# A two-layer FFN inside a fused attention, FFN and top-1 expert kernel: 512-token chunks whose hidden blocks go straight into the second product

## The diff under test

The FFN takes three chunks of 512 tokens. A hidden block (12 matmuls of 512 columns) is no longer kept for the chunk: with two buffers for it, its four token tiles are multiplied by its rows of w_out at once, into four PSUM banks (4 to 7) that accumulate over the 16 blocks. TensorE's order is hidden block n + 1, then the second product of block n. The tiles of x2 of a chunk are saved by ScalarE (even) and VectorE (odd), and their transposes and gate products are spread over the next chunk's blocks; x of the next chunk is transposed and split in four pieces during blocks 8 to 12. The first chunk's x is transposed and split inside attention's last two tiles. w_out is rounded and subtracted in 16 pieces by ScalarE and VectorE in the first chunk, GpSimd no longer takes part. The gate's weights are loaded at the start and are 16 columns wide. Nothing is a loop any more. w_in is loaded and kept by blocks of 128 units, and the SBUF plan is laid out anew.

```diff
-    NC = 2 * B
-    WP = 4
-    PIECE = KF * DM // WP
+    CT = 4
+    CW = CT * P
+    NC = NU // CT
...
+        x_parts = put("x_parts", [P, 2, 2, KD, CW], f32r)
+        g_sb = put("g_sb", [P, 2, CW])
+        g_hi = put("g_hi", [P, 2, CW], f32r)
+        g_lo = put("g_lo", [P, 2, CW], f32r)
+        x2_sb = put("x2_sb", [P, CT, DM])
+        x2_t = put("x2_t", [P, 2, DM])
...
             def load_x(c):
-                to = x_first if c == 0 else x_chunk
-                for g in range(KD):
-                    sp.dma_start(to[:, g, :, :].rearrange("p t c -> p (t c)"),
-                                 x_pairs[KD * (c // 2) + g, :, (c % 2) * HALF:(c % 2 + 1) * HALF])\
-                        .then_inc(x_loaded, 16)
+                for kd in range(KD):
+                    for b in range(B):
+                        first, end = max(c * CT, b * NT), min(c * CT + CT, b * NT + NT)
+                        if first < end:
+                            sp.dma_start(x_raw[:, kd, first - c * CT:end - c * CT, :].rearrange("p t c -> p (t c)"),
+                                         x_pairs[KD * b + kd, :, (first - b * NT) * P:(end - b * NT) * P])\
+                                .then_inc(x_loaded, 16)
...
+                    sp.wait_ge(x_ready, KD * (c + 1))
                     load_x(c + 1)
+                for tt in range(CT):
+                    u = CT * c + tt
+                    x2_was_saved(sp, u)
+                    sp.dma_start(x2_by_tile[u // NT, u % NT, :, :], x2_sb[:, tt, :]).then_inc(x2_stored[tt], 16)
...
-            for c in range(WP):
-                pool.wait_ge(w_out_rounded, c + 1)
-                nc.gpsimd.tensor_tensor(flat(w_out_lo)[:, c * PIECE:(c + 1) * PIECE],
-                                        w_out_raw[:, c * PIECE:(c + 1) * PIECE],
-                                        flat(w_out_hi)[:, c * PIECE:(c + 1) * PIECE].bitcast(f32), ALU.subtract)\
-                    .then_inc(w_out_split, 1)
...
+            def x_split(c, kd):
+                m = KD * c + kd
+                bank = kd if c == 0 else 2
+                dve.wait_ge(x_hi_done, m + 1)
+                nc.vector.tensor_tensor(x_parts[:, c % 2, 1, kd, :], ps[:, bank, :],
+                                        x_parts[:, c % 2, 0, kd, :].bitcast(f32), ALU.subtract).then_inc(x_lo_done, 1)
...
+                    if g == NT * NH - 2:
+                        x_split(0, 0)
+                        x_split(0, 1)
...
+            x_split(0, 2)
+            x_split(0, 3)
             invert_sums(NH - 1)
             result(NH - 1, 0)
             result(NH - 1, 1)
...
+            def unit(n):
+                m = n % 2
                 dve.wait_ge(relu_done, n + 1)
+                nc.vector.tensor_tensor(g_sb[:, m, :], g_sb[:, m, :], g_sb[:, m, :], ALU.mult).then_inc(g_step, 1)
...
+            def w_out_rest(ft):
+                dve.wait_ge(w_out_rounded, ft + 1)
+                nc.vector.tensor_tensor(w_out_lo[:, ft, :], w_out_raw[:, ft * DM:(ft + 1) * DM],
+                                        w_out_hi[:, ft, :].bitcast(f32), ALU.subtract).then_inc(w_out_split, 1)
+            def save_x2(u):
+                dve.wait_ge(ff2_done, u + 1)
+                if u >= CT:
+                    dve.wait_ge(x2_stored[u % CT], 16 * (u // CT))
+                nc.vector.tensor_copy(x2_sb[:, u % CT, :], ps[:, 4 + u % CT, :]).then_inc(x2_saved[1], 1)
...
+            for n in range(NC * KF):
+                c, ft = n // KF, n % KF
+                unit(n)
+                if c == 0:
+                    w_out_rest(ft)
+                if ft == 0 and c >= 1:
+                    save_x2(CT * (c - 1) + 1)
+                    save_x2(CT * (c - 1) + 3)
+                if ft >= 1 and c >= 1:
+                    turned, known = gated_at(ft - 1)
+                    for j in turned:
+                        x2_rows_t(CT * (c - 1) + j)
+                    for j in known:
+                        if j >= 1:
+                            top(CT * (c - 1) + j - 1)
+                if c < NC - 1 and KF // 2 < ft <= KF // 2 + KD:
+                    x_split(c + 1, ft - KF // 2 - 1)
+                unit_lo(n)
+                if c >= 1 and ft == CT + 2:
+                    top(CT * c - 1)
...
+            def x_round(c, kd):
+                m = KD * c + kd
+                bank = kd if c == 0 else 2
+                act.wait_ge(x_ready, m + 1)
+                nc.scalar.activation(x_parts[:, c % 2, 0, kd, :], ps[:, bank, :], ACT.Copy).then_inc(x_hi_done, 1)
...
+                    if g == NT * NH - 2:
+                        x_round(0, 0)
+                        x_round(0, 1)
             save_half(2 * NH - 2)
+            x_round(0, 2)
+            x_round(0, 3)
...
+            def relu(n):
                 act.wait_ge(hidden_ready, n + 1)
+                if n >= 2:
+                    act.wait_ge(g_ready, n - 1)
+                nc.scalar.activation(g_sb[:, n % 2, :], ps[:, n % 2, :], ACT.Relu).then_inc(relu_done, 1)
+            def unit_hi(n):
                 act.wait_ge(g_step, 2 * n + 2)
...
+            def round_w_out(ft):
+                nc.scalar.activation(w_out_hi[:, ft, :], w_out_raw[:, ft * DM:(ft + 1) * DM], ACT.Copy)\
+                    .then_inc(w_out_rounded, 1)
...
+            for n in range(NC * KF):
+                c, ft = n // KF, n % KF
+                relu(n)
+                if n == 1:
+                    act.wait_ge(pairs_stored, 16 * PAIRS)
+                if c == 0:
+                    round_w_out(ft)
+                if ft == 0 and c >= 1:
+                    save_x2(CT * (c - 1))
+                if ft >= 1 and c >= 1:
+                    for j in gated_at(ft - 1)[1]:
+                        save_logits(CT * (c - 1) + j)
+                if c < NC - 1 and KF // 2 < ft <= KF // 2 + KD:
+                    x_round(c + 1, ft - KF // 2 - 1)
+                unit_hi(n)
+                if ft == 0 and c >= 1:
+                    save_x2(CT * (c - 1) + 2)
...
+            def x_transpose(c, kd):
+                bank = kd if c == 0 else 2
+                if c == 0 and kd == 2:
+                    pe.wait_ge(exp_done, NT * NH)
+                if kd == 0:
+                    pe.wait_ge(x_loaded, 16 * x_loads(c))
+                if c >= 1:
+                    pe.wait_ge(x_lo_done, KD * c + kd)
+                    if c >= 2:
+                        pe.wait_ge(x2t_done, CT * (c - 1))
+                for tt in range(CT):
+                    last = nc.tensor.transpose(ps[:, bank, tt * P:(tt + 1) * P], x_raw[:, kd, tt, :], ident[:, :])
+                last.then_inc(x_ready, 1)
...
+                    if g == NT * NH - 2:
+                        x_transpose(0, 0)
+                        x_transpose(0, 1)
+            x_transpose(0, 2)
+            x_transpose(0, 3)
             for part in range(3):
                 values(NH - 1, 1, part)
             for c in range(2):
                 fold_half(NH - 1, c)
...
+            def hidden(n):
+                c, ft = n // KF, n % KF
+                if ft == 0:
+                    pe.wait_ge(x_lo_done, KD * (c + 1))
+                if n >= 2:
+                    pe.wait_ge(relu_done, n - 1)
                 for kd in range(KD):
+                    last = split_product(ps[:, n % 2, :], (w_in_hi[:, ft, kd, :], w_in_lo[:, ft, kd, :]),
+                                         (x_parts[:, c % 2, 0, kd, :], x_parts[:, c % 2, 1, kd, :]),
+                                         kd == 0, kd == KD - 1)
+                last.then_inc(hidden_ready, 1)
+            def x2_product(n):
+                c, ft = n // KF, n % KF
+                pe.wait_ge(g_ready, n + 1)
+                if c == 0:
+                    pe.wait_ge(w_out_split, ft + 1)
+                for tt in range(CT):
+                    if ft == 0 and c >= 1:
+                        x2_was_saved(pe, CT * (c - 1) + tt)
+                    rows = slice(tt * P, (tt + 1) * P)
+                    last = split_product(ps[:, 4 + tt, :], (g_hi[:, n % 2, rows], g_lo[:, n % 2, rows]),
+                                         (w_out_hi[:, ft, :], w_out_lo[:, ft, :]), ft == 0, ft == KF - 1)
+                    if ft == KF - 1:
+                        last.then_inc(ff2_done, 1)
+                if ft < KF - 1:
+                    last.then_inc(ff2_step, 1)
...
             pe.wait_ge(w_in_split, 1)
...
+            hidden(0)
+            for n in range(NC * KF):
+                c, ft = n // KF, n % KF
+                if n + 1 < NC * KF:
+                    hidden(n + 1)
+                if c >= 1:
+                    turned, known = gated_at(ft)
+                    for j in known:
+                        x2_logits(CT * (c - 1) + j)
+                    for j in turned:
+                        x2_transpose(CT * (c - 1) + j)
+                if c < NC - 1 and KF // 2 <= ft < KF // 2 + KD:
+                    x_transpose(c + 1, ft - KF // 2)
+                if n == 0:
```

(213 more changed lines are left out.)

131 lines of the change are left out of this document (23 added, 108 removed).

## The computation

```python
# attention with masking by hash bucket: batch 2, 8 heads, 768 tokens, head size 64
scores = np.where(q_bucket == k_bucket, scale * q @ k.T, -1e9)
x = softmax(scores) @ v                     # laid out as 1536 tokens x 512
# FFN, 512 -> 2048 -> 512
h = x @ w_in
r = np.maximum(h, 0.0)
x = (s * (r * r) + b) @ w_out
# top-1 of 8 experts, 512 -> 1024 -> 512
e_idx = np.argmax(x @ w_gate, axis=1)       # gate weight: its softmax value
eom = sigmoid(x @ w_output_gate)
out[mask] = gate_w[mask, None] * eom[mask, e, None] * (relu(x[mask] @ w1[e]) @ w2[e])
```

## The kernel as it stood

| What | Value |
|---|---|
| median of three runs | 820.16 us |
| the profiled execution: its own time, its span | 820.2 us, 818.4 us |
| TensorE busy | 737.4 us, 90% of the span |
| VectorE, ScalarE, GpSimd busy | 455.5, 333.2, 196.3 us |
| TensorE's clock, mean granted | 0.972 of full |
| FFN, from the first transpose of x to the last second product | 298.1 to 591.6 us |
| from there to the start of the expert choice's table work (onehot) | to 599.5 us |
| gate product of one tile (8 matmuls, two passes for each of 4) | 1.05 us |
| GpSimd's four subtractions for w_out_lo, each | 4.55 to 4.93 us |
| granted clock from 305 to 310 us | 0.64 |

### One profiled run, no edit

The page is one execution under the profiler, slowest core; times in us unless marked ns, Lnnn a source line. Parts: engine busy times, 40 slices in busy tenths (PEclk is TensorE's granted clock), DMA queues, the critical chain, the costliest instruction groups (busy, mean ns, idle before and its releaser), DMA issues.

```text
span 818.4 us, 12683 instructions
## 1 busy us (share of the span) xinstructions
PE 737.4 (90%) x4092; PEld 658.5 (80%) x4093; DVE 455.5 (56%) x884; ACT 333.2 (41%) x650; POOL 196.3 (24%) x208
## 2 busy tenths in 40 slices
PE   1899999999999968999999999999936989999994
PEld 1788888888888868989988998998834868888883
DVE  4788888888888837912731571273064583223221
ACT  1676777777777734411430341142003362112110
POOL 4444455445555016100000000000001221111211
PEclk9999999999999989999999999999967999999998
DMA  5644353543532200010010001000027360111110
GB/s 122 173 114 104 95 141 94 152 108 101 142 91 65 76 22 1 0 52 26 1 52 13 13 2 50 27 1 14 18 94 262 129 244 13 51 39 38 38 51 25
DMA packets 30346, 58.41 MB, mean 71 GB/s; under 512 B 5727, under 2 KB 10591, under 8 KB 30304
## 3 DMA queue, kind: packets, MB, share of 16 engines
q1 hardware_dynamic: 27616, 50.08, 21.1%
q0 software_dynamic: 2400, 7.34, 2.7%
q10 hardware_dynamic: 288, 0.43, 0.2%
HBM read 44.08 MB, written 9.96 MB: 66 GB/s over the span
## 4 chain that ended last, share of the span: by engine, by line
PE 76%; DVE 15%; ACT 3%; issue 3%; DMA 1%; ACTq 0%; POOL 0%; DVEq 0%; POOLq 0%
PE ps L1181 51%; PE ps L1226 6%; DVE pt_lo L719 5%; PE ps L1240 4%; DVE neg_max L705 4%; PE ps L1197 3%; PE ps L1254 3%; PE ps L1214 2%; PE ps L1215 2%; ACT pt_hi L1024 2%; PE ps L1339 1%; PE ps L1424 1%; DVE g_sb L777 1%; PE ps L1400 1%; DVE row_bias L711 1%
## 5 line engine op out<-in xcount | busy, mean ns | idle before, releaser
L1024 ACT ACTIVATE pt_hi<-ps 128x384 fp32r<-128x384 f32 x192 | 83.9, 488 | 63.4 <-PE ps L1226 61.4
L1012 ACT ACTIVATE probs<-ps,row_bias,row_scale 128x768 f32<-128x768 f32 x96 | 95.4, 994 | 26.4 <-DVE row_bias L711 25.9
L705 DVE TENSOR_REDUCE neg_max<-ps 128x1 f32<-128x768 f32 x96 | 91.0, 948 | 24.4 <-PE ps L1215 24.3
L719 DVE TENSOR_TENSOR pt_lo<-ps,pt_hi 128x768 fp32r<-128x768 f32 x96 | 91.5, 953 | 14.5 <-ACT pt_hi L1024 14.1
L1226 PE MATMUL ps<-ident,probs 128*128 128x128 f32 x576 | 80.7, 277 | 19.3 <-DVE pt_lo L719 19.0
L1181 PE MATMUL ps<-x_hi,w_in_hi 128*128 128x384 f32 x256 | 88.7, 346 | 6.5 <-DVE x_lo L771 3.6
L1226 PEld LDWEIGHTS ps<-ident,probs 128*128 128x128 f32 x576 | 65.7, 142 | 35.3 <-issue 22.0
L1181 PE MATMUL ps<-x_lo,w_in_hi 128*128 128x384 f32 x256 | 87.3, 341 | 0.0
L1181 PE MATMUL ps<-x_hi,w_in_lo 128*128 128x384 f32 x256 | 87.2, 341 | 0.0
L1181 PE MATMUL ps<-w_sb,xe_hi 128*128 (+1 forms) x224 | 74.3, 414 | 5.4 <-DVE xe_lo L944 2.8
L1181 PE MATMUL ps<-w_sb,h_hi 128*128 (+1 forms) x224 | 72.7, 406 | 3.0 <-issue 3.0
(11 more groups left out here) (185 smaller groups left out, 1399.5 us busy)
## 6 DMA issues: line engine op xcount, KB each, us to landing
w_raw<-in_moe_w SPq DMA_DIRECT2D x12, 1024.0 KB, 5.7
q_raw<-in_q SPq DMA_DIRECT2D x32, 192.0 KB, 4.0
k_raw<-in_k SPq DMA_DIRECT2D x30, 192.0 KB, 4.6
w_in_raw<-in_moe_w_in SPq DMA_DIRECT2D x16, 256.0 KB, 4.0
w_out_raw<-in_moe_w_out SPq DMA_DIRECT2D x16, 256.0 KB, 3.9
v_nat<-in_v SPq DMA_DIRECT2D x16, 192.0 KB, 2.5
q<-q SPq DMA_DIRECT2D x16, 192.0 KB, 2.8
x_pairs<-x_pair SPq DMA_DIRECT2D x8, 384.0 KB, 2.5
```

The costliest lines, as they stand in the source:

```text
L705: nc.vector.tensor_reduce(neg_max[:, m], banks(2 * (g % 2), 2), AX.XY, ALU.max, negate=True).then_inc(stats_step, 1)
L719: nc.vector.tensor_tensor(pt_lo[:, c, :, cols].rearrange(halves, a=2), banks(4, 2).rearrange("p a (k n) -> p a k n", n=P), pt_hi[:, c, :, ...
L1012: nc.scalar.activation(probs[:, m, :].rearrange("p (c n) -> p c n", c=2), banks(2 * m, 2), ACT.Exp, bias=row_bias[:, m:m + 1], scale=row_s ...
L1024: nc.scalar.activation(pt_hi[:, c, a * HT:(a + 1) * HT, x * P:(x + 1) * P], ps[:, 4 + a, 0:HALF].rearrange("p (k n) -> p k n", n=P), ACT.C ...
```

## Timing with the edit

The kernel now needs 1.8% less time.

The changed kernel takes 804.83 us (median of four runs, 804.32 to 805.09), beside 820.28 us for the kernel before; the ratio is 0.982, with a 95% interval of 0.9807 to 0.9833. The span of the profiled execution went from 818.4 to 803.2 us, 15.2 us less.

A forecast was written before the change was run, and what follows sets the result against it. The prediction took the FFN to stay bound by TensorE. Its terms 7 + 2 + 3 + 1 gave 13 to 14 us off 820.2, so 806.5 us, range 800 to 813.

The forecast's parts named there:

- TensorE sets the end, with the loss at the start: FFN: matmuls follow without a gap inside a chunk; TensorE idles only at start and end, the start losing most, about 10 us.
- The first x, split inside attention's tail: FFN start: splitting x while attention still runs removes TensorE's 3.56 us wait for the first split of x.
- The toll on attention's tail: Attention's tail: about 1.5 us more, as ScalarE and VectorE get two pieces of x each before the last head's last tile.
- GpSimd's subtraction and VectorE's 4.6 us steps: First FFN chunk: a 4.64 us VectorE step beside GpSimd's w_out subtraction costs 2.85 us idle; the subtraction moves to VectorE.
- The start's term of 7 us: FFN start: about 10 us of losses removed, against 1.5 us in attention's tail and 1.2 us new idle; net about 7 us.
- The low clock as 3.5 us that would come back: FFN start, 303.16 to 310 us: 24 matmuls at 0.32 us where 0.17 us is the later pitch, some 3.5 us more.
- Wider products, 2 us: FFN's first product: 768 matmuls at 0.17 us become 576 at 0.23 us, 133 against 131 us, 2 us saved.
- The narrower gate, 3 us: FFN gate: 96 matmuls of 128 columns (8 in 1.05 us) become 16 columns wide, put at 3 us saved.
- The tail, 1 us: Last second product to expert choice, 8.4 us: four tiles in two bank pairs instead of one and a half, 1 us less.
- The danger named: FFN short buffer: ScalarE and VectorE missing 5.4 us by 0.5 us per block loses 24 us, giving 830 us; slower 0.04.

## Looking back

### Why the prediction was right in sum, and where its terms missed

The main cause: the first FFN chunk no longer stalls. Before the change TensorE waited there for the split of the first x (3.56 us) and for VectorE steps of 4.6 us beside GpSimd's subtraction of w_out (2.85 us), and its clock fell behind both waits. In the kernel before, its 192 matmuls of the first product took 41.0 us (303.16 to 344.14 us) where their pace of 0.1735 us makes 33.3 us, and they began 4.6 us later than in the changed kernel. The changed kernel idles 0.9 us there. So 4.6 + 7.7 - 0.9 = 11.4 us of the 15.2 us between the spans lie at the FFN's start. Two parts of the change carry this. With the preparation of the first x put back behind attention the changed kernel took 808.77 us (0.9875 of the kernel before, where the changed kernel has 0.982). With w_out's subtraction put back on GpSimd it took 814.81 us (0.9948). With both put back it took 818.89 us, 1.0002 of the kernel before (0.999 to 1.0013), and nothing of the gain was left. The kernel before with both of these parts was not run, so what the 512-token chunks add on top of them has no time of its own; the traces' differences for it are given below.

**TensorE sets the end, with the loss at the start: right.** From 345 to 590 us the kernel before has no gap on TensorE, and from 340 to 570 us the changed one has none either.

**The first x, split inside attention's tail: right in kind.** It took away an idle time of 3.56 us and 1.47 us of transposes that stood in line. The toll on attention's tail, put at 1.5 us, was 0.5 to 0.8 us: attention's last matmuls (its fold) start at 297.87 us against 297.39 us before, and 297.07 us in the changed kernel with x prepared late, though ScalarE's and VectorE's pieces do stand between the last steps of the softmax. With the preparation of x alone put back, the first product starts 3.2 us later.

**GpSimd's subtraction and VectorE's 4.6 us steps: right, and the strongest part.** In the kernel before, moving the subtraction for w_out alone from GpSimd to VectorE gave 815.06 us, 0.9947 (0.9927 to 0.9967). In its trace the steps of VectorE are 0.48 to 0.69 us and TensorE's 2.85 us of idle are gone. The Trainium skill, "SBUF — State Buffer", section "SBUF: two separate sides", says that VectorE and GpSimd share one pair of ports as an exclusive lock, held for a whole instruction, which a VectorE operation with two SBUF inputs needs against a GpSimd operation that reads SBUF. The trace agrees: with the subtraction back on GpSimd in the changed kernel, such a VectorE step begun at 319.18 us beside a GpSimd step ended at 323.82 us, 0.55 us behind GpSimd's end at 323.27 us, where it takes 0.69 us alone.

**The start's term of 7 us: the cause was right, the size too small.** The prediction counted 10 us of losses and took off 2.7 us for new ones. The traces show 11.4 us net. It left out that the clock fell a second time, behind the 2.85 us of idle (granted 0.83 from 320 to 330 us), which cost 1.7 us, and that 1.47 us of transposes left the line, and it put the toll on attention's tail about 1 us too high. Against that, it put the first low clock too high, as the next paragraph says.

**The low clock as 3.5 us that would come back: a miss in size.** The prediction took 24 matmuls at 0.32 us each for the stretch from 303.16 to 310 us; that product is 7.7 us, longer than the stretch. In the trace the slow pace ends at 308.70 us: 17 matmuls took 5.54 us in place of 2.95 us, so the low clock cost 2.6 us. With 20 filler matmuls in the first idle time the kernel before kept its clock at 1.00 and took 819.71 us, 1.0008 (0.9998 to 1.0018) of its time. TensorE reached the next wait sooner, and that wait grew from 2.85 to 3.8 us, which takes back about 1 us of the 2.6 us. The profiled executions keep 1.5 us of gain, the timed runs none; where the rest goes is not shown. In the changed kernel that wait is gone as well, so it takes nothing back.

**Wider products, 2 us: right.** A first-product matmul costs 0.227 us at 512 columns (three in 0.68 us, 341.03 to 341.71) and 0.1735 us at 384: 576 against 768 of them are 130.6 against 133.2 us, 2.6 us.

**The narrower gate, 3 us: wrong.** Eight gate matmuls in the last tiles take 1.16 and 1.06 us at 128 columns and 1.06 and 0.96 us at 16, 0.1 us less per tile, where 3 us in all would be 0.25 us per tile. With the gate padded to 128 columns again the changed kernel took 805.37 us, 0.9825 (0.981 to 0.984), which can't be told from 0.982. The step that failed was to take the columns for what sets the pace. The Trainium skill, "TensorE: Matmul & The Clock Gate", section "LDWEIGHTS (loading the stationary operand)", makes the load of the weights a matter of the stationary side's columns alone; an estimate by its formula is 107 ns for 128. The trace agrees: the start-to-start time of a gate matmul within a group is 0.11 us at either width.

**The tail, 1 us: right.** From the start of the last second-product matmul to the start of the expert choice's table work it is 7.2 us against 8.3 us, with four tiles to finish in place of one and a half.

**The danger named, that the steps of ScalarE and VectorE for one block outlast the 5.4 us of its matmuls: it did not come, and is real.** The two VectorE steps predicted at 0.74 us (0.558 us at 384 columns, by 4/3) take 0.69 us, and no block waits between 340 and 570 us. One held step of 4.6 us in that chain does break it: with GpSimd's subtraction back, TensorE idled 5.04 and 2.24 us, and the kernel lost 10 us, where the kernel before, with all blocks of a chunk kept, lost 4.3 us to the same subtraction.

Sum: 7 + 2 + 3 + 1 us were forecast and 11.4 + 2.6 + 0.4 + 1.1 us found. Behind the start of the table work 0.8 us were lost, and 0.7 us as idle before the last second product. The rest, about 1.2 us, lies in the FFN and was not traced to one cause. Counted from start to start up to the last second-product matmul, transposes and gate products take 12.3 us in place of 14.8 us, in part because two tiles' worth of them moved behind that point, and the second product takes 133.7 us in place of 131.4 us, the 0.7 us of idle included. So the 2.6 us too many in the gate's term covered over half of the 4.4 us that the start's term lacked, and the total of 806.5 us came near 804.8 us through two errors of opposite sign. That closeness is luck.

### What to carry to other kernels

Look at the first chunk of a stage by itself: its stalls are invisible in the stage's average, and here they were three quarters of the gain between the two traces, while the new tiling without the two parts that removed them gave nothing (818.89 us, ratio 1.0002). Before a wait or a low clock is counted as a saving, look for the next wait behind it, which can take a part of it back. A shorter buffer made this kernel more sensitive to a step held by another engine (10 us lost against 4.3 us), so move such neighbours (GpSimd beside VectorE) out of the way in the same change. And price a small fp32 matmul by its measured pitch, not by its columns: here it was 0.11 us with 16 columns and with 128.

### What the runs showed of the hardware

With the subtraction back on GpSimd in the changed kernel, VectorE steps on SBUF data that began beside a GpSimd step ended 0.55 us behind it, as if held until its end: 4.59 us at 303.22 us and 5.03 us at 307.74 us, for steps that take 0.69 us alone.

The granted clock after a short idle time is not a function of its length alone. Behind 1.99 us of idle it stayed at 1.00 with the late preparation of x alone, and was 0.66 from 300 to 305 us with GpSimd's subtraction put back too, though the FFN's start is the same in both. Behind 3.56 us of idle, matmuls of 384 columns came every 0.32 us until about 308.5 us in the kernel before and until about 307 us with the subtraction moved to VectorE, before they returned to 0.17 us.
